# Routing features turned in SBUF, one block, single waits in top-k, and the first loads and subtractions shared out

**Profile.** One profiled execution on the slowest core, in us unless ns is written; L12 is line 12 of the kernel. 1 busy time (PEld: TensorE's weight loads), 2 busy tenths in 40 slices (PEclk: granted clock), 3 DMA queues, 4 the chain that ended last, 5 costly groups with the idle time before them and its releaser, 6 DMA issues. The chain is left out here.

```text
span 1370.1 us, 20103 instructions
## 1 busy us (share of the span) xinstructions
PE 1195.9 (87%) x5832; PEld 1024.2 (75%) x5833; DVE 927.0 (68%) x1803; ACT 577.1 (42%) x1203; POOL 746.5 (54%) x598
## 2 busy tenths in 40 slices
PE   4888888889889988788988259999999999999997
PEld 3777777778778877677776247788787878788886
DVE  5999999999999999999995645242433324242221
ACT  3555555555555555555553124242432424242221
POOL 4877777777777787778772022333433433343231
PEclk9866576666665567756675559999999999999999
DMA  7401110131011211110302007242415243311120
GB/s 237 148 10 52 53 39 14 53 83 44 9 53 53 71 22 51 52 53 8 76 9 56 0 22 261 85 168 72 172 60 184 70 169 104 130 59 59 52 66 5
DMA packets 81071, 102.34 MB, mean 75 GB/s; under 512 B 47919, under 2 KB 49199, under 8 KB 81010
## 3 DMA queue, kind: packets, MB, share of 16 engines
q1 hardware_dynamic: 70082, 71.28, 17.3%
q0 software_dynamic: 10320, 30.16, 6.8%
q10 hardware_dynamic: 608, 0.15, 0.0%
HBM read 84.52 MB, written 20.71 MB: 77 GB/s over the span
## 5 line engine op out<-in xcount | busy, mean ns | idle before, releaser
L752 PE MATMUL ps_o<-vA,pT 128*128 128x65 f32 (+3 forms) x1600 | 320.1, 360 | 28.1 <-ACT pT L451 27.8
L752 PEld LDWEIGHTS ps_o<-vA,pT 128*128 128x128 f32 (+3 forms) x1600 | 281.6, 261 | 79.4 <-ACT pT L451 62.1
L387 POOL TENSOR_SCALAR probs<-scores,top 128x576 f32<-128x576 f32 x142 | 244.7, 1723 | 164.8 <-DVE top L533 136.9
L533 DVE MAX8 top<-work 128x8 f32<-128x576 f32 x432 | 304.7, 747 | 0.0
L527 DVE MATCH_REPLACE8 work<-top,work 128x576 f32<-128x576 f32 x288 | 211.7, 743 | 0.0
L391 POOL TENSOR_TENSOR probs<-probs,expd 128x576 f32<-128x576 f32 x142 | 199.8, 1407 | 11.9
L737 PE MATMUL ps_p<-ident,probs 128*128 128x128 f32 x576 | 138.4, 384 | 73.5 <-POOL probs L391 72.7
L1012 DVE SCALAR_TENSOR_TENSOR y_sb<-ps_o,slot_weight,prev 128x512 f32<-128x512 f32 x43 | 32.3, 751 | 223.8 <-PE ps_o L1073 112.0
L877 POOL DMA_INDIRECT out<-y_sb,out_rows x43 | 52.1, 1212 | 212.4 <-DVE y_sb L1012 203.6
L737 PEld LDWEIGHTS ps_p<-ident,probs 128*128 128x128 f32 x576 | 90.3, 193 | 92.1 <-POOL probs L391 86.6
L694 PE MATMUL ps_s<-kH,qS 128*128 128x288 f32 x320 | 146.2, 461 | 12.9 <-POOL kL L362 9.6
(11 more groups left out here) (147 smaller groups left out, 2006.4 us busy)
## 6 DMA issues: line engine op xcount, KB each, us to landing
raw<-w SPq DMA_DIRECT2D x16, 2048.0 KB
q_raw<-q_t SPq DMA_DIRECT2D x64, 144.0 KB, 3.0
k_raw<-k_t SPq DMA_DIRECT2D x64, 144.0 KB, 3.0
out<-zeros SPq DMA_DIRECT2D x18, 256.0 KB
vA<-v SPq DMA_DIRECT2D x32, 128.0 KB, 2.4
x_dram<-o_fin SPq DMA_DIRECT2D x31, 128.0 KB, 2.2
xt<-x_dram SPq DMA_DIRECT2D x2, 1024.0 KB, 6.6
xt<-x_dram SPq DMA_DIRECT2D x1, 1280.0 KB, 7.1
```

What stands on the lines that cost most here:

```text
L387: nc.gpsimd.tensor_scalar(probs[:, s % PRING, :], scores[:, s % RING, :], top[:, s % RING, ROUNDS - 1, 7:8], None, ALU.is_ge).then_inc(mas ...
L533: nc.vector.max(top[:, r, n + 1, :], work[:, a, :])\
L752: mm = nc.tensor.matmul(ps_o[a:z, 0:HD + 1], pT[0:rows, s % 2, c * P + a:c * P + z], vA[u][0:rows, h, c, :], start=(c == 0), stop=(c == KB))
```

**Starting point.**

| | us |
|---|---|
| median of 3 runs (lowest to highest) | 1370.82 (1370.63 to 1371.42) |
| the profiled execution's own time | 1371.84 |
| its span | 1370.1 |
| TensorE busy | 1195.9 (87%) |
| VectorE busy | 927.0 (68%) |
| ScalarE busy | 577.1 (42%) |
| GpSimd busy | 746.5 (54%) |
| TensorE's mean granted clock | 0.794 |

**Computes.**

```python
def reference(q, k, v, w_gate, w_noise, noise, w1, w2):      # q, k, v: (4, 8, 576, 64)
    scores = (1 / sqrt(64)) * q @ k^T
    kth = 32nd largest of each row;  scores = where(scores >= kth, scores, -1e9)
    attn = exp(scores - max);  attn = attn / (sum(attn) + 1e-9)
    x = (attn @ v) as 2304 tokens x 512 features              # 8 heads side by side
    noisy = x @ w_gate + log1p(exp(x @ w_noise)) * noise      # 2304 x 8 experts
    top2 = the two largest of noisy;  top2_w = exp(top2_l - max), divided by their sum
    for e in range(8): out[tokens of e] += top2_w * (relu(x @ w1[e]) @ w2[e])   # w1: 512x1024, w2: 1024x512
```

**Patch.** Attention's output is no longer loaded back for the router. TensorE turns o_fin (three groups for each pair) and ScalarE copies it to xT, features on partitions, from which the logits of each span of rows are taken; the last batch's first three pairs are multiplied during its last tiles, and the last pair is normalised, turned and multiplied in pieces. The store to x_dram stays, for the gathers. In top-k each lane waits on its own semaphore values, and the counts run on instead of being set back. The first q and k loads go out on two queues, and VectorE makes the first head's low parts, GpSimd the second's. Scores of the first tiles use two PSUM tiles in turn. In routing, running sums are scans and one accumulated product, rounding is done in f32, the row table is made first with one-hots in four quarters (fp32r), and the weights get a product of their own, behind the first expert tile's first layer. Both blocks are one, with no barrier; the first expert's weights are split during routing, in SBUF that attention has left.

```diff
-    turn_at = {(2 * b + 3, 1 + 3 * k): t for b in range(len(ROUTED) - 2) for k, t in enumerate(range(ROUTED[b], ROUTED[b + 1]))}
-    logits_at = {(i, s + 1): t for (i, s), t in turn_at.items()}
-    EXP_AT = (ITERS - 1, 14)
+    late_spans = [n for n, span in enumerate(spans) if span[0] == BATCHES - 1]
+    partial_at = {14: late_spans[0:1], 15: late_spans[1:3], 16: late_spans[3:4], 17: late_spans[4:5]}
+    EXP_AT = (LAST, 9)
...
+        W = sb("W", [P, 2, 4, DC * F], F32R)
...
-        def load_x(eng, t0, t1, c0, c1):
-            eng.dma_start(xt[:, t0:t1, c0:c1],
-                          x_dram[t0 * P:t1 * P, c0:c1].rearrange("(t p) d -> p t d", p=P)).then_inc(x_in, 16)
+        def load_raw(eng, tile, source, pair, h):
+            for half in range(2):
+                eng.dma_start(tile[half * HD:(half + 1) * HD, :],
+                              source[bass.ds(pair, 1), h * HD:(h + 1) * HD, :].rearrange("a p s -> (a p) s")).then_inc(qk_in[h], 16)
...
+            def keep_x(pair, n):
+                at = xT[:, (pair // PAIRS_B) % 2, pair % PAIRS_B, :]
+                act.wait_ge(o_turned, 3 * pair + n + 1)
+                if n == 0:
+                    nc.scalar.activation(at[0:HD, 0:MID * P], ps_x[0:HD, 0:MID * P], ACT.Copy).then_inc(xT_copied, 1)
...
-            sp.wait_ge(x_out[1], 64 * ITERS + 1)
-            load_x(sp, EARLY, T, DONE, D)
...
+            pool.wait_ge(slots_ready, 1)
+            for u in range(2):
+                pool.wait_ge(x_out[u], 64 * ITERS + 1)
+            pool.wait_ge(zero_out, 16 * (T + 1))
...
+            for h in range(2):
+                load_raw(act, k_raw[h], k_t, 0, h)
+            high_q(0, 0, 0)
+            high_k(0, 0, 0)
+            for g in range(2):
+                copy_scores(g, g, ps_p if g % 2 else ps_s)
+            high_q(0, 0, 1)
+            high_k(0, 0, 1)
+            for g in range(2, AHEAD):
+                copy_scores(g, g, ps_p if g % 2 else ps_s)
+            for g in range(EXP_AHEAD):
+                exponentials(g, g)
...
-                    dve.wait_ge(scores_copied, lanes[1][0] + 1)
-                    dve.sem_inc(chain[0], -STEPS)
-                    for g, r, a in lanes:
-                        nc.vector.max(top[:, r, 0, :], scores[:, r, :]).then_inc(max_ready, 1)
-                    dve.wait_ge(max_ready, lanes[1][0] + 1)
-                    dve.sem_inc(chain[1], -STEPS)
-                    for n in range(ROUNDS - 1):
...
+                    done = STEPS * (QT * i + c)
+                    for g, r, a in lanes:
+                        dve.wait_ge(scores_copied, g + 1)
+                        nc.vector.max(top[:, r, 0, :], scores[:, r, :]).then_inc(max_ready, 1)
+                    for n in range(ROUNDS - 1):
+                        for g, r, a in lanes:
+                            if n:
+                                dve.wait_ge(chain[a], done + 2 * n)
+                            else:
+                                dve.wait_ge(max_ready, g + 1)
+                            nc.vector.match_replace(work[:, a, :], top[:, r, n, :],
+                                                    scores[:, r, :] if n == 0 else work[:, a, :],
+                                                    LOWEST).then_inc(chain[a], 1)
+                        for g, r, a in lanes:
+                            dve.wait_ge(chain[a], done + 2 * n + 1)
+                            nc.vector.max(top[:, r, n + 1, :], work[:, a, :])\
+                                .then_inc(kth_ready if n == ROUNDS - 2 else chain[a], 1)
...
+            def last_rows(n, j0, j1):
+                dve.wait_ge(o_copied, QT * (PAIRS - 1) + j1)
+                nc.vector.tensor_scalar(o_rec[:, 1, j0:j1, 0], o_raw[:, 1, j0:j1, HD], 1e-9, None, ALU.add).then_inc(last_step, 1)
+                dve.wait_ge(last_step, 2 * n + 1)
+                nc.vector.reciprocal(o_rec[:, 1, j0:j1, 1], o_rec[:, 1, j0:j1, 0]).then_inc(last_step, 1)
+                dve.wait_ge(last_step, 2 * n + 2)
+                nc.vector.tensor_tensor(o_fin[:, 1, j0:j1, :], o_raw[:, 1, j0:j1, 0:HD],
+                                        o_rec[:, 1, j0:j1, 1:2].to_broadcast([P, j1 - j0, HD]), ALU.mult).then_inc(last_norm, 1)
+            dve.wait_ge(qk_hi, 1)
+            rest = qS[0][0][0:HD, 0:S]
+            nc.vector.tensor_tensor(rest, q_raw[0][0:HD, :], rest, ALU.subtract).then_inc(first_lo, 1)
+            dve.wait_ge(qk_hi, 2)
+            nc.vector.tensor_tensor(kL[0][0][:, :], k_raw[0][:, :], kH[0][0][:, :], ALU.subtract).then_inc(first_lo, 1)
...
+            last_rows(0, 0, 6)
+            last_rows(1, 6, 7)
+            last_rows(2, 7, 8)
+            dve.wait_ge(logits_done, len(spans))
+            nc.vector.tensor_copy(logit_sb[:, :, :], ps_h[:, 0, 0:T * 2 * E].rearrange("p (t e) -> p t e", t=T)).then_inc(part_ready, 1)
+            last_rows(3, 8, 9)
+            dve.wait_ge(part_ready, 1)
+            dve.wait_ge(rest_done, 1)
+            nc.vector.tensor_tensor(logit_sb[HD:P, EARLY, :], logit_sb[HD:P, EARLY, :], ps_p[HD:P, 1, 0:2 * E], ALU.add).then_inc(sum_ready, 1)
+            dve.wait_ge(rest_done, 2)
+            nc.vector.tensor_tensor(logit_sb[:, EARLY + 1:T, :], logit_sb[:, EARLY + 1:T, :],
+                                    ps_h[:, 1, 0:(LATE - 1) * 2 * E].rearrange("p (t e) -> p t e", t=LATE - 1), ALU.add).then_inc(sum_ready, 1)
...
+            nc.vector.tensor_tensor_scan(so_far[:, :, :].rearrange("p e t -> p (e t)"), keep[:, :, :].rearrange("p e t -> p (e t)"),
+                                         member[:, :, :].rearrange("p e t -> p (e t)"), 0.0, ALU.mult, ALU.add).then_inc(member_ready, 1)
+            dve.wait_ge(prefix_done, 1)
+            ahead = ps_h[:, 1, P:P + E * T].rearrange("p (e t) -> p e t", e=E)
+            count = ps_h[:, 1, P + E * T:P + E * T + E]
+            link(nc.vector.tensor_scalar(room[:, 0, :], count, 63.5, BIG, ALU.add, ALU.add))
+            link(nc.vector.tensor_scalar(room[:, 1, :], room[:, 0, :], BIG, float(P), ALU.subtract, ALU.max))
+            link(nc.vector.tensor_tensor_scan(start[:, 1:E], ones[:, 0:E - 1], room[:, 1, 0:E - 1], 0.0, ALU.mult, ALU.add))
+            link(nc.vector.tensor_tensor(place[:, :, :], ahead, start[:, :].unsqueeze(2).to_broadcast([P, E, T]), ALU.add))
+            for c in range(2):
+                last = nc.vector.tensor_tensor(picked[:, c, :, :], place[:, :, :].rearrange("p e t -> p t e"), hot[:, c * T:(c + 1) * T, :], ALU.mult)
+            link(last)
+            link(nc.vector.tensor_reduce(slot_f[:, :], picked[:, :, :, :].rearrange("p c t e -> p (c t) e"), AX.X, ALU.add))
+            link(nc.vector.tensor_scalar(at_tile[:, :], slot_f[:, :], -63.5, BIG, ALU.add, ALU.add))
+            link(nc.vector.tensor_scalar(at_tile[:, :], at_tile[:, :], BIG, None, ALU.subtract))
+            nc.vector.tensor_tensor(at_lane[:, :], slot_f[:, :], at_tile[:, :], ALU.subtract)
+            link(nc.vector.tensor_tensor(tile_hot[:, :, :], iota_t[:, :].unsqueeze(1).to_broadcast([P, 2 * T, WIDE]),
+                                         at_tile[:, :].unsqueeze(2).to_broadcast([P, 2 * T, WIDE]), ALU.is_equal))
+            for c in range(2):
+                last = nc.vector.tensor_tensor(row_hot[:, c * T:(c + 1) * T, :], tile_hot[:, c * T:(c + 1) * T, :],
+                                               token[:, :].unsqueeze(2).to_broadcast([P, T, WIDE]), ALU.mult)
+            link(last)
+            QUARTER = T // 2
+            for k in range(4):
+                part = slice(k * QUARTER, (k + 1) * QUARTER)
+                nc.vector.tensor_tensor(lane_hot[:, part, :], iota_p[:, :].unsqueeze(1).to_broadcast([P, QUARTER, P]),
+                                        at_lane[:, part].unsqueeze(2).to_broadcast([P, QUARTER, P]), ALU.is_equal).then_inc(hot_ready, 1)
...
+            for half in range(2):
+                lo_weights(0, 0, 0, half)
+            dve.wait_ge(table_done, 1)
+            nc.vector.tensor_scalar(table[:, :], ps_p[:, 0, 0:MAXT], -1.0, float(N), ALU.mult, ALU.add).then_inc(slots_ready, 1)
...
+            nc.vector.tensor_copy(opens[:, :], etab_f[:, :]).then_inc(plan_ready, 1)
+            link(nc.vector.reciprocal(weight[:, 0, :], weight[:, 1, :]))
+            link(nc.vector.tensor_tensor(weight[:, 1, :], gap[:, :], weight[:, 0, :], ALU.mult))
+            link(nc.vector.tensor_copy(weight_hi[:, :, :], weight[:, :, :]))
+            link(nc.vector.tensor_tensor(weight_lo[:, :, :], weight[:, :, :], weight_hi[:, :, :], ALU.subtract))
...
+            lo_weights(0, 0, 1, 0)
             lo_x(0)
-            for half in range(2):
-                lo_weights(0, 0, 1, half)
+            for c, part in enumerate((weight_hi, weight_lo)):
+                link(nc.vector.tensor_tensor(weight_hot[:, :, c * WIDE:(c + 1) * WIDE], tile_hot[:, :, :],
+                                             part[:, :, :].rearrange("p c t -> p (c t)").unsqueeze(2).to_broadcast([P, 2 * T, WIDE]),
```

(126 more changed lines are left out.)

697 lines of the change are left out of this document (286 added, 411 removed).

**Outcome.**

| | before | after |
|---|---|---|
| median, us (lowest to highest) | 1371.05 (1370.63 to 1371.42) | 1322.5 (1319.26 to 1324.83) |
| profiled execution's own time, its span | 1371.84, 1370.1 | 1320.2, 1318.5 |
| VectorE busy | 927.0 | 919.6 |
| TensorE busy, mean granted clock | 1195.9, 0.794 | 1172.4, 0.812 |

A forecast was written before the change was run, and what follows sets the result against it. It took VectorE to bound attention and one serial chain the stretch between attention and experts. Terms of -5, -14, -10, -22, -2 and +4 sum to -49 us, giving 1322 us, between 1308 and 1338.

The forecast's parts named there:

- Routing: Added logits to the table of rows: fewer VectorE steps and single-pass products cut 49 us to 27, -22 us.
- Top-k: Attention: single waits close a gap of about 0.2 us in each of 72 rounds, -14 us if VectorE stays the bound.
- Start: Kernel start: two load queues, first remainders on VectorE and single waits bring the first MAX8 from 13.83 near 9, -5 us.
- Last batch's logits: Last o_raw to added logits: turning in SBUF, with turns between the last tiles, cuts 16 us to 6, -10 us.
- Table to first expert product: Between routing's table and the first expert product: the barrier goes and w1 is already split, -2 us.
- Behind the first product: Behind the first expert product: 36 weight products cost TensorE some 7 us, earlier weight loads return about 3, +4 us.
- The way to slower: Attention: 135 turns of o_fin fill TensorE at its lower clock level throughout, about 1433 us; slower given 0.03.

**Why the prediction was right.**

Forecast: 1322 us, with -5 at the start, -14 in attention, -10 in the last block, -22 in routing, -2 from the table to the first expert product, +4 behind it. Measured: 1322.5 us. The total is nearer than its terms: three of them missed by 2.5 us and more and cancelled, which is luck. (The terms below are from one profiled execution of each kernel, whose spans differ by 51.6 us, where the medians differ by 48.6.)

The main cause of the outcome is that two serial chains got shorter: routing lost 23.7 us, from the added logits to the table of rows (49.1 to 25.4), and top-k 19.0 us (720.5 to 701.5 from the first MAX8 to the masking of the last tiles). The last batch's logits gave 9.1 us and the start 2.4; 2.6 were given back behind the table.

- **Routing, -22 forecast (fewer steps on VectorE, single-pass products behind parts of the one-hots, against a split of w1 put first), -23.7 measured.** The mechanism held. VectorE's chain from the added logits to its last one-hot fell from 33.4 to 20.9 us, since the sums step by step became two scans and a product and the weights left the path; no run took these steps back alone, so this part rests on the two timelines. The 15.75 us wait for the product became none, since the product is one pass in place of two and runs while VectorE makes the last quarters and splits w1. With both products alone put back to f32 the table's stretch grew by 7.3 us and the kernel to 1334.8 us, 12 more, of which the rest lies behind the first expert product and is only partly explained. Splitting w1 ahead of the table cost next to nothing: TensorE's product ended at 756.93 and VectorE's split at 757.41.
- **Top-k, -14 forecast (each lane waits on its own values, 72 rounds), -19.0 measured: right mechanism, a term sized too small.** I had read 0.15 us of gap and "about 0.2" against back to back. A round took 9.89 us before and 9.63 after, 0.26 x 72 = 18.7. The joint wait was not the only cost in it: with the running counts alone, waits still joint, the kernel took 1363.1 us (-8), with the single waits and the set-backs moved away from behind the wait 1354.1 (-17), with both 1353.0 (-18). And it is worth about the same in either kernel: with the old waits back in the new kernel it took 1341.6 us (+19). VectorE stayed the bound. Some 1.4 of the 19.0 us are only moved: with single waits the last masking comes later behind the first, for want of ScalarE's exponentials, so the net is nearer 17.6.
- **Start, -5 forecast (loads on two queues, the first subtractions on VectorE, single waits), -2.4 measured.** With the single waits alone the first MAX8 already came at 11.66 instead of 13.83; the two queues and the subtractions won only another 0.2 us in the profiled run. The first copy of q started at 7.05 us, later than the 5.91 of before, and ate what the shorter subtractions gave. In the other profiled runs with this start the first MAX8 lay at 10.12 to 10.63, so this term varies by over 1 us.
- **Last batch's logits, -10 forecast (attention's output turned in SBUF between the last tiles, 6 us left behind them), -9.1 measured.** From the last o_raw to the added logits it was 2.4 us, not my 6, but the last o_raw came 4.4 us later behind the first masking. About 1.4 of that is the later second masking, which goes with the single waits: with the joint waits back, the last o_raw came only 3.0 us later. The rest is the work put between the last tiles, which was only half hidden: with these logits behind the last tile instead, the last tile's product started 3.2 us earlier and the stretch was 2.7 us longer.
- **Table to first expert product, -2 forecast (no barrier, w1 already split), +1.0 measured: the step that failed.** The barrier did go and w1 was already split, but the earlier split also freed the buffer that w1 is loaded to at 757.4, so the 2 MB load for the second expert was issued at 757.61, 0.93 us before the gather, which then landed 5.8 us behind the end of its issue instead of 2.4. With this load held back until the gathered tile was turned, the stretch was 8.15 us, 1.6 less than before the change and near the forecast. It was no clear gain for the kernel: the median was 1319.8 us, 2.7 less, but in the profiled execution (1320.8 us) TensorE ran longer at half clock behind that stretch and its first tile's output came only 0.2 us earlier. I had booked that load's earlier start only as a gain. By the Trainium skill, "DMA: Bandwidth & Descriptors", section "Queues, rings and completion order", each DMA engine goes round-robin between the queues that have work, a packet at a time; the trace shows little of a share for the gather: its tile was there at 765.5 us, when some 2.3 MB, as much as load and gather together, had been moved.
- **Behind the first product, +4 forecast (7 us for the weights' product, 3 given back by earlier loads), +1.6 measured.** The weights' product took 4.20 us and not 7: it ran at full granted clock, at 0.117 us a product, where the row products took 0.219 at half clock.
- **The way to slower did not come.** It had the turns of o_fin hold TensorE at its lower clock level through attention. TensorE was busy 606.51 of 702 us there, at a mean granted clock of 0.69; from 350 to 708 us it was busy 312.36 us at 0.70 with the turns, and 317.70 at 0.64 before. (The forecast's sum for this way took 36 us won outside attention; its terms give 35.) Behind the last maskings and in routing the granted clock was 0.50, its lower level of 1.2 GHz, throughout, in both kernels.

**What to carry to other kernels.**

On an engine that is busy 98% of a stretch, look at the start-to-start times of one round: a wait for the operation just before, and a semaphore set back behind that wait, cost 0.1 us each here, and 72 rounds made 17 to 18 us of them. Wait for the older of two results where the data allow it, and let counts run on. When something is moved earlier, list what its end sets free: here it started a 2 MB load just ahead of the one small gather that everything waited for, and the gathered tile came 3.4 us later. A wait put on the load took that away. But follow such a gain to the next outputs before you book it: here TensorE's lower clock took it back within two tiles of the profiled execution.

**What the runs showed of the hardware.**

- A bare wait for the operation just before on VectorE costs about 0.13 us against independent work: the value load started 0.04 us behind the MAX8 pair's end with it and 0.09 us before it without. Over the 72 rounds that was 9 us (712.03 to 703.11 from the first MAX8 to the masking). The Trainium skill, "VectorE: DVE Perf Modes", section "The DRAIN you can't avoid", has that eight chained copies with a semaphore after each took as long as with one after the last, so that the semaphore costs nothing extra; these rows differ.
- The same GpSimd copy of 128x1 took 0.18 us while VectorE stood idle and 2.08 us while VectorE split w1, ending at 816.69, where the first of that split's two instructions (2.29 us each) ended and the second started. In before, GpSimd's timeline, then VectorE's:

```profile
812.61 0.18 POOL L855 COPY tile_rows<-table 128x1 uint32<-128x1 uint32 x1 [81.06 <-POOLq L806]
...
814.61 2.08 POOL L855 COPY tile_rows<-table 128x1 uint32<-128x1 uint32 x1
```

```profile
814.35 4.50 DVE L974 TENSOR_TENSOR w1l<-raw,w1h 128x2048 fp32r<-128x2048 f32 x2 [2.31 <-ACT w1h L917]
```

The other way round it may be so too. In after, this cast of 36 elements ended at 762.18, with GpSimd's memset, where a cast of 43 elements took 0.18 us (VectorE's timeline, then GpSimd's):

```profile
760.01 0.18 DVE L870 CAST opens<-etab_f 128x43 int32<-128x43 f32 x1
...
760.61 1.57 DVE L873 CAST weight_hi<-weight 128x36 fp32r<-128x36 f32 x1
```

```profile
760.20 0.97 POOL L479 DMA_INDIRECT xin<-x_dram,tile_rows  x1 [0.28 <-POOL tile_rows L477]
761.17 0.97 POOL L514 MEMSET prev<- 128x1024 f32 x1
```

Both fit what the Trainium skill says in "SBUF — State Buffer", section "SBUF: two separate sides": the two engines share a pair of ports, which a GpSimd operation, or a VectorE operation in a two-port mode or (against a GpSimd operation that reads SBUF) with two SBUF inputs, holds for the whole instruction. For the copy the trace agrees: the split has two such inputs. For the cast it is not shown: every run with this cast has the memset at the same place and the same 1.57 us, so that a cast to fp32r takes that long by itself was not ruled out, nor does a row tell its mode.
